# One load for the q and k of a head, and another order of the first loads on the sync queue

## What was changed

The two loads that put the same q and k rows onto the two halves of the partitions become one load whose source is repeated twice; its semaphore then counts 16 per head in place of 32, and the two waits on it follow. At the start of the sync queue, the q and k of head 1 and the v of head 0 are issued before the wait for the cumulative sums; before, they were issued behind the broadcast load of head 0.

```diff
--- before.py
+++ after.py
@@ -366,9 +366,8 @@
 
             def load_qk(x, par):
                 need(sp, qk_split, 2 * (x - 1))
-                for at in (0, DH):
-                    sp.dma_start(qk_raw[par][at:at + DH, :], qkT[bass.ds(x, 1), :, :].rearrange("a d n -> (a d) n")
-                                 ).then_inc(qk_loaded[par], 16)
+                sp.dma_start(qk_raw[par][:, :], qkT[bass.ds(x, 1), :, :].rearrange("a d n -> (a d) n").partition_broadcast(2)
+                             ).then_inc(qk_loaded[par], 16)
 
             def load_v(x):
                 need(sp, v_split, x)
@@ -381,12 +380,12 @@
                 sp.dma_start(cum_bc[par][:, :], row.partition_broadcast(P)).then_inc(cum_loaded[par], 16)
 
             load_qk(0, 0)
+            load_qk(1, 1)
+            load_v(0)
             sp.wait_ge(cum_ready, 1)
             sp.dma_start(cum_dram[:, :], cum_s[:, :]).then_inc(cum_stored, 16)
             sp.wait_ge(cum_stored, 16)
             load_cum(0, 0)
-            load_v(0)
-            load_qk(1, 1)
             load_cum(1, 1)
 
             def store_y(c, j):
@@ -715,12 +714,12 @@
             ins.then_inc(cumT_ready, 1)
 
             def k_hi_copy(x, par):
-                dve.wait_ge(qk_loaded[par], 32 * (x // 2 + 1))
+                dve.wait_ge(qk_loaded[par], 16 * (x // 2 + 1))
                 need(dve, score_done, QT * (x - 1))
                 nc.vector.tensor_copy(k_hi[par][:, :], k_raw[par]).then_inc(k_hi_done, 1)
 
             def q_hi(x, par):
-                dve.wait_ge(qk_loaded[par], 32 * (x // 2 + 1))
+                dve.wait_ge(qk_loaded[par], 16 * (x // 2 + 1))
                 need(dve, score_done, QT * (x - 1))
                 nc.vector.tensor_scalar(q_st[par][:, :], q_raw[par], -SCALE, None, ALU.mult).then_inc(q_hi_done, 1)
```

## What the kernel has to compute

```python
def attn(q, k, v, s):          # 4 batches, 8 heads, 576 positions, 64 wide
    scores = q @ k.T / sqrt(64)
    cum = cumsum(maximum(s, 0), axis=-1)
    scores = where(causal, -1e9, scores + minimum(-(cum[:, None] - cum[None, :]), 0))
    attn = exp(scores - max(scores))
    return (attn / (sum(attn) + 1e-9)) @ v

x = attn(...)                                     # to 2304 tokens x 512
h = maximum(maximum(x @ w1, x @ w2), x @ w3)      # 2304 x 768
y = h @ w_out                                     # 2304 x 512
out = ((y @ w_a) * (y @ w_b)) @ w_out2            # through 2304 x 1536, back to 512
```

## Baseline

| | us |
|---|---|
| median of 3 runs | 1014.57 |
| lowest, highest run | 1012.01, 1017.26 |
| the profiled execution's own time | 1014.57 |
| span in its profile | 1012.6 |
| TensorE busy in the span | 972.7 |
| VectorE, ScalarE, GpSimd busy | 481.4, 429.9, 237.1 |
| mean granted TensorE clock | 0.976 of full speed |

### Its profile

How to read it: one execution, slowest core, us unless ns; L and a number is a source line. 1 busy time by engine, 2 the same in 40 slices (tenths; PEclk the granted TensorE clock), 3 DMA queues, 4 the chain that set the end, 5 groups by cost and what they waited for, 6 DMA issues and landing times.

```text
span 1012.6 us, 18390 instructions
## 1 busy us (share of the span) xinstructions
PE 972.7 (96%) x6213; PEld 942.9 (93%) x6213; DVE 481.4 (48%) x1151; ACT 429.9 (42%) x1070; POOL 237.1 (23%) x438
## 2 busy tenths in 40 slices
PE   3778799999999999999999999999999999999998
PEld 2666799999999999999999999999999999999998
DVE  6888788667667767664324543212112112112111
ACT  4677566666666666664133432112112112112111
POOL 4877864443443442441000000000000000000000
PEclk9976799999999999999999999999999999999999
DMA  7444542332332332300021431100100100100000
GB/s 190 115 128 131 139 123 67 90 78 74 80 83 69 82 96 52 102 8 24 1 102 60 153 125 47 62 0 0 62 0 8 54 0 16 46 0 26 5 0 31
DMA packets 31465, 64.11 MB, mean 63 GB/s; under 512 B 3712, under 2 KB 18048, under 8 KB 31424
## 3 DMA queue, kind: packets, MB, share of 16 engines
q1 hardware_dynamic: 31424, 63.60, 22.0%
HBM read 54.08 MB, written 9.51 MB: 63 GB/s over the span
## 4 chain that ended last, share of the span: by engine, by line
PE 88%; issue 0%; DVE 0%
PE bank L1073 30%; PE bank L989 23%; PE bank L1084 15%; PE bank L1011 8%; PE bank L970 5%; PE bank L942 5%; PE bank L957 4%; DVE soft L755 0%; DVE x_raw L774 0%; DVE o_stage L898 0%; DVE pt_lo L762 0%; DVE neg_max L755 0%
## 5 line engine op out<-in xcount | busy, mean ns | idle before, releaser
L888 DVE TENSOR_TENSOR g_raw<-bank,a_sb 128x384 f32<-128x384 f32 x72 | 40.2, 558 | 285.4 <-PE bank L1073 285.3
L989 PE MATMUL bank<-xs_hi,w_hi 128*128 128x288 f32 x576 | 174.1, 302 | 0.5 <-issue 0.5
L989 PE MATMUL bank<-xs_lo,w_hi 128*128 128x288 f32 x576 | 169.8, 295 | 0.0
L989 PE MATMUL bank<-xs_hi,w_lo 128*128 128x288 f32 x576 | 169.6, 294 | 0.0
L1073 PE MATMUL bank<-y_hi,w2b_lo 128*128 128x384 f32 x432 | 145.2, 336 | 0.0
L1073 PE MATMUL bank<-y_lo,w2b_hi 128*128 128x384 f32 x432 | 145.0, 336 | 0.0
L1073 PE MATMUL bank<-y_hi,w2b_hi 128*128 128x384 f32 x432 | 145.0, 336 | 0.0
L755 DVE CUSTOM_DVE_ANT_0 soft<-bank,soft 128x128 f32<-128x128 f32 (+4 forms) x160 | 86.4, 540 | 77.1 <-PE bank L942 53.5
L477 POOL TENSOR_SCALAR soft<-soft,rden 128x128 f32<-128x128 f32 (+4 forms) x160 | 99.0, 631 | 84.2 <-DVE rden L749 84.2
L538 ACT ACTIVATE soft<-soft,neg_max 128x128 f32<-128x128 f32 (+4 forms) x160 | 95.6, 598 | 43.6 <-DVE neg_max L755 43.4
L665 ACT ACTIVATE a_sb<-bank 128x384 f32<-128x384 f32 x72 | 35.3, 490 | 182.5 <-PE bank L1073 180.5
(11 more groups left out here) (88 smaller groups left out, 2115.9 us busy)
## 6 DMA issues: line engine op xcount, KB each, us to landing
qk_raw<-in_qkT SPq DMA_DIRECT2D x64, 288.0 KB, 4.4
w_raw<-in_w SPq DMA_DIRECT2D x40, 384.0 KB, 3.4
cum_bc<-cum_dram SPq DMA_DIRECT2D x32, 288.0 KB, 3.4
v_raw<-in_v SPq DMA_DIRECT2D x32, 160.0 KB, 2.2
y_raw<-y_dram SPq DMA_DIRECT2D x6, 768.0 KB, 4.8
outT<-o_stage SPq DMA_DIRECT2D x24, 192.0 KB, 1.9
y_dram<-m_tmp SPq DMA_DIRECT2D x16, 144.0 KB, 1.8
y_dram<-h_raw SPq DMA_DIRECT2D x16, 144.0 KB, 1.8
```

Of the source, the lines that this page charges most:

```text
L989: ins = nc.tensor.matmul(up_ps[g], up1_w(w, f, g, kc), x[:, kc, :], start=(kc == 0 and at == 0), stop=(kc == KC - 1 and at == 2))
```

## Expected

TensorE was taken to set the time, busy 589 of 592 us after 420 us. With +0.2 us on the first bias, nothing from the joined load, and the clock left open, it predicted 1014.5 us, range 1010.5 to 1018.5.

## On the chip

New time over old: 1.051, so slower.

| | before | after |
|---|---|---|
| median, us | 1014.15 | 1065.67 |
| lowest to highest of 4 runs | 1012.01 to 1017.26 | 1065.38 to 1066.29 |
| ratio to before (95% interval) | | 1.051 (1.0496 to 1.0523) |
| span in the profile | 1012.6 | 1063.5 |
| TensorE busy | 972.7 | 982.8 |

The account below looks back on a forecast made before the run.

Parts of the forecast that it names:

- The joined load moves the same bytes and is worth nothing on the path: Load of q and k, every head: joining saves one issue of about 0.55 us, same bytes, nothing gained on the path.
- Engines wait for q and k 0.5 us once, so they have slack: Loads of q and k: no engine waits long for them, beyond 0.5 us once, so the joined load changes nothing.
- The store of the sums lands 1 us later, the broadcast 0.8 us earlier, +0.2 us: Head of sync queue: store lands 1 us later, broadcast takes 3.4 us instead of 4.2; first bias +0.2 us.
- TensorE is full after 420 us, so only the start can move the end directly: Behind the head TensorE sets the time, busy 589 of 592 us after 420 us; only the start moves the end.
- The strongest way to slower: the store held up by 2 us and a longer stretch at half clock, 1020 us: At the start: store held up 2 us, half-clock stretch some us longer, 1020 us; slower by over 0.5% given 0.08.

## Review

### Why the prediction was wrong

The main cause of the measured outcome is the joined load of q and k. Its access pattern has the two copies as the outermost dimension, so its 576 KB run over 2 of the 16 DMA engines, at 53 GB/s, which is 11 us per head; before, the two loads of 288 KB were landed 4.4 us after their issue (median). With the joined load alone, in the old order, the kernel took 1064.73 us; with both parts 1065.67; with the new order alone 1018.82; before 1014.15 to 1015.54. With the new order and the joined load written with the 64 rows outermost and the two copies inside, it took 1015.76.

**The joined load moves the same bytes and is worth nothing on the path.** This is the step that failed. I counted bytes and the time to issue them (0.55 us saved per head, which was true: one issue of 0.55 us in place of two) and took for granted that one instruction would be spread like two. In the stretch in which only joined loads ran, the DMA share was 0.13, two engines of sixteen, at 53 GB/s. The waits and the queueing behind these loads then cost 51 us, where the prediction had nothing. A load whose outermost dimension was 2 but which read no row twice gave the same 53 GB/s and 1065.75 us; one with 4 outermost gave 106 GB/s, a share of 0.26, and 1028.06 us. So the repetition is not the cause, and the rate goes with the outermost dimension. The Trainium skill, "DMA: Bandwidth & Descriptors", section "Rules for kernel authors", says that an outermost dimension of size c below 16, such as a leading zero-stride broadcast, confines the whole DMA to at most c engines. By that rule the joined load has two engines and the one of four heads has four, and both traces agree.

**Engines wait for q and k 0.5 us once, so they have slack.** That was true of q and k before the change and not the right question. The two engines carry q and k and also their sixteenth of every other load. I work it out per head: half of 576 KB and a sixteenth of the 832 KB of broadcast, v and weight piece (288, 160 and 384) make 340 KB on each of the two engines, an estimate of 13 us at 26.5 GB/s, where a head took 11.2 us before. With the change it took 15.2 us from head 3 to head 7; the estimate leaves 2 us of that open. The wait showed up elsewhere: the broadcast of the sums landed in 13.7 us in place of 3.4, VectorE waited 28.4 us in the first 220 us for weight pieces (4.1 before), and ScalarE and TensorE waited for VectorE. The lag, by which a head's load is issued later than before, was 19.6 us at the load of head 3, 35.6 at that of head 7 and 50.9 at that of head 13, and stayed there. My reading is that the feed-forward work of TensorE then spaces the heads, which before, too, were 15.2 us apart from head 12 to head 13, enough for 340 KB. With a load of 4 outermost the same sum gives 196 KB and 7.6 us, below 11.2. There the first bias was 9.7 us late and the lag stood still from head 7 to head 13 (14.7 and 14.4 us), as the sum has it, but it had grown by 5 us between heads 3 and 7, which the sum doesn't give.

**The store of the sums lands 1 us later, the broadcast 0.8 us earlier, +0.2 us.** Too small even for the order by itself. With the new order alone the store landed 2.8 us later and the first bias began at 13.31 us in place of 10.76, and the kernel was slower by 0.26% (0.1% to 0.42%). The mechanism, a store held up by what was issued ahead of it, was right; the term was mis-sized by almost three times (2.8 us for 1), and the broadcast gave back 0.3 us (3.9 us in place of 4.2) and not 0.8. With the joined load written with the rows outermost and the same 1.3 MB ahead, the store landed 1.2 us later and the first bias began 0.6 us later, so for a joined load written that way this part of the prediction was close. In the changed kernel the same order was worth next to nothing: 1065.67 us with it, 1064.73 without it, though it put the first bias at 30.33 us instead of 18.83. By the load of head 7 the two kernels were within 0.6 us of each other.

**TensorE is full after 420 us, so only the start can move the end directly.** The first half was right, and it served to read the result: the loss is complete by about 196 us. The conclusion did not follow from it. What I called the start was the first 11 us; the stretch that could lose time was all of the time in which TensorE has gaps, in the kernel before about the first 120 us.

**The strongest way to slower: the store held up by 2 us and a longer stretch at half clock, 1020 us.** Its first half described the order alone, where the store was held up by 2.8 us and the kernel took 1018.82 us; its second half was not seen there, since the mean granted clock of that trace was 0.976, as before. It left out the part of the change that cost 50 us. In the traces of the kernels before and after the mean granted clock was 0.976 and 0.981, and the other executions of the kernel after, with clocks from 0.949 to 0.981, all took 1065.4 to 1067.1 us. TensorE's idle time grew from 39.9 to 80.7 us of the span, 40.8 of the 50.9 us: the loss is mainly waiting, not a lower clock. Its busy time grew by the other 10.1 us, which was not followed up.

### What to carry to other kernels

Before two loads are joined into one, look at the outermost dimension of the new load's source pattern and not only at its bytes: a repeat of 2 put outside the rows made a load of 576 KB slower than two of 288 KB. In a profile, look for a DMA share that stands still at a small multiple of 1/16 while a load is awaited; here 0.13 and 0.26 were the sign of a load on two and on four engines, and the waits turned up at other loads as well. And look at what is issued ahead of a transfer that heads the critical chain, even where it is only prefetch: 1.3 MB ahead of the store cost 2.8 us here with two loads per head, and 1.2 us with one load with the rows outermost.

### What the runs showed of the hardware

- With rows of 4.6 KB, a load with an outermost dimension of 2 moved 53 GB/s and one with 4 moved 106 GB/s, at DMA shares of 0.13 and 0.26. That is 26.5 GB/s for an engine; a row took 178 ns in both.
- Issuing is not always short. With two joined loads outstanding, the issue of v took 8.75 us; in the old order one of the later broadcasts took 7.87 us to issue. In the kernel before no issue in the first 60 us took over 1.2 us, and with two loads of 4 outermost ahead of it v was issued in 0.47 us. So a slow load can also hold up the queue that issues behind it. What fills up was not tried.
- The joined load with the rows outermost let the store land in 3.2 us, where the two separate loads in the same order needed 4.8 us; the first bias began at 11.34 and 13.31 us. Both have the same bytes ahead of the store. Why was not followed up.
